# The last 64 rows of two heads in one block of 128 rows, turned by one full transpose

**Trace summary.** One profiled execution on the slowest core, in us unless ns is written; L12 is line 12 of the kernel. 1 busy time (PEld: TensorE's weight loads), 2 busy tenths in 40 slices (PEclk: granted clock), 3 DMA queues, 4 the chain that ended last, 5 costly groups with the idle time before them and its releaser, 6 DMA issues.

```text
span 942.2 us, 18036 instructions
## 1 busy us (share of the span) xinstructions
PE 919.9 (98%) x5632; PEld 818.9 (87%) x5632; DVE 480.3 (51%) x1110; ACT 417.2 (44%) x758; POOL 485.4 (52%) x729
## 2 busy tenths in 40 slices
PE   5999999999999899999999999999999999999998
PEld 4777777877777699999999999999999888888886
DVE  5888888888888543222222222222224544444443
ACT  4778777777777543322222222322323422222221
POOL 7888787888885576433333332332752333333320
PEclk9999999999999999999999999999999999999999
DMA  5435434444343010010000100100221211111101
GB/s 142 125 99 144 132 107 123 124 131 134 102 118 110 19 29 14 17 51 17 27 25 17 34 17 18 33 17 22 89 93 52 68 45 45 45 45 45 45 23 34
DMA packets 67030, 60.68 MB, mean 64 GB/s; under 512 B 13616, under 2 KB 58672, under 8 KB 66992
## 3 DMA queue, kind: packets, MB, share of 16 engines
q1 hardware_dynamic: 53424, 46.02, 17.5%
q10 hardware_dynamic: 13568, 14.16, 4.6%
HBM read 36.18 MB, written 14.16 MB: 53 GB/s over the span
## 4 chain that ended last, share of the span: by engine, by line
PE 94%; ACT 2%; DVE 1%; DMA 1%; issue 1%; POOL 0%; SPq 0%; ACTq 0%; POOLq 0%; DVEq 0%
PE rows_ps L1205 21%; PE rows_ps L1261 10%; PE bank_d L1140 9%; PE rows_ps L1157 8%; PE turn_a L1120 7%; PE turn_a L1225 5%; PE turn_b L1225 5%; PE bank_c L1225 5%; PE bank_d L1225 5%; PE bank_d L1283 5%; PE bank_c L1283 5%; PE bank_c L1108 2%; PE turn_b L1125 1%; PE turn_a L1271 1%; PE turn_b L1271 1%
## 5 line engine op out<-in xcount | busy, mean ns | idle before, releaser
L456 POOL TENSOR_TENSOR act_l<-gate,act_h 128x384 fp32r<-128x384 f32 x96 | 97.2, 1013 | 224.1 <-ACT act_h L983 224.1
L1205 PE MATMUL rows_ps<-x_parts,wi_h 128*128 128x384 f32 x768 | 210.7, 335 | 0.0
L763 DVE TENSOR_TENSOR gate<-rows_ps,half_relu 128x384 f32<-128x384 f32 x96 | 53.5, 558 | 274.3 <-ACT half_relu L979 274.3
L1205 PEld LDWEIGHTS rows_ps<-x_parts,wi_h 128*128 128x128 f32 x768 | 140.1, 188 | 0.9 <-issue 0.9
L1205 PE MATMUL rows_ps<-x_parts,wi_l 128*128 128x384 f32 x384 | 128.3, 334 | 0.0
L703 DVE SCALAR_TENSOR_TENSOR probs<-rows_ps,thresh,probs 128x576 f32<-128x576 f32 x144 | 117.4, 815 | 16.9 <-ACT probs L890 15.8
L890 ACT ACTIVATE probs<-rows_ps,row_max 128x576 f32<-128x576 f32 x144 | 106.8, 742 | 34.1 <-DVE row_max L697 33.3
L979 ACT ACTIVATE half_relu<-rows_ps,halves 128x384 f32<-128x384 f32 x96 | 55.8, 581 | 147.5 <-PE rows_ps L1205 147.4
L697 DVE TENSOR_REDUCE row_max<-rows_ps 128x1 f32<-128x576 f32 x144 | 107.9, 752 | 24.8 <-PE rows_ps L1157 21.2
L1157 PE MATMUL rows_ps<-k_t,q_t 128*128 128x288 f32 x640 | 115.9, 316 | 3.2 <-DVE q_t L685 1.8
L494 POOL TENSOR_SCALAR probs<-probs,row_inv 128x576 f32<-128x576 f32 x144 | 107.4, 746 | 2.8 <-issue 1.5
(11 more groups left out here) (141 smaller groups left out, 1869.8 us busy)
## 6 DMA issues: line engine op xcount, KB each, us to landing
q_t<-q_t SPq DMA_DIRECT2D x30, 320.0 KB, 4.3
stage<-in_moe_w_in SPq DMA_DIRECT2D x24, 256.0 KB, 2.9
q_raw<-in_q SPq DMA_DIRECT2D x16, 256.0 KB, 2.6
k_raw<-in_k SPq DMA_DIRECT2D x16, 256.0 KB, 2.6
v_raw<-in_v SPq DMA_DIRECT2D x16, 256.0 KB, 2.7
wo_raw<-in_moe_w_out SPq DMA_DIRECT2D x8, 512.0 KB, 3.9
y_raw<-x_scratch SPq DMA_DIRECT2D x16, 256.0 KB, 2.8
out<-y_out ACTq DMA_DIRECT2D x16, 256.0 KB, 2.3
```

The source lines that it names most:

```text
L456: pool.tensor_tensor(dst, src, rounded.bitcast(F32), ALU.subtract).then_inc(done, 1)
L1205: ins = pe.matmul(rows_ps[:, 0, m % 2, 0:CH], w[:, t, P * f:P * f + P], x[:, e, t, :], start=(i == 0), stop=(i == len(jobs) - 1))
```

**Timings so far.**

| what | before |
|---|---|
| device time, median of 3 | 943.86 us |
| the profiled execution | 944.0 us, its span 942.2 us |
| PE busy | 919.9 us, 98% |
| PEld busy | 818.9 us, 87% |
| DVE busy | 480.3 us, 51% |
| ACT busy | 417.2 us, 44% |
| POOL busy | 485.4 us, 52% |
| granted TensorE clock | 1.00 |
| PE's share of the chain that ended last | 94% |

**Reference program.**

```python
scores = scale * np.matmul(q, k.transpose(0, 1, 3, 2))        # q, k, v: (4, 8, 576, 64) f32
thresh = np.max(scores, axis=-1, keepdims=True) - tau
scores = np.where(scores >= thresh, scores, -1000000000.0)
attn = np.exp(scores - np.max(scores, axis=-1, keepdims=True))
attn = attn / (np.sum(attn, axis=-1, keepdims=True) + 1e-09)
x = np.matmul(attn, v)                                        # then to (2304, 512)
h = x @ w_in                                                  # 512 -> 2048
g = np.where(h >= 1, h, np.where(h <= -1, 0.0, (h + 1) ** 2 / 4.0))
x2 = g @ w_out                                                # 2048 -> 512
h2 = x2 @ w2_in                                               # 512 -> 1024
solu = h2 * softmax(h2)
out = (layernorm(solu) * g_ln) @ w2_out                       # 1024 -> 512
```

**Change tried.** The last 64 rows of head 0 and of head 1 are loaded into one block, head 0 on partitions 0 to 63 and head 1 on partitions 64 to 127, by two transfers where there was one. That block is kept under head 0; head 1 has four blocks left to split. The unit of the ends is two transposes of 128 rows (one for Q, one for K) where it was four of 64 rows (one for each head of each). The columns in the bank are the same as before. The zeroing of the unused half of the raw ends goes, and with it two counts of a semaphore.

```diff
-        PADS = 6
+        PADS = 4
...
+            def load_side(dst, src, p, loaded):
+
+                sp.dma_start(dst[:, :, 0:FULL, :],
+                             src[p, :, 0:FULL * P, :].rearrange("h (p t) d -> p h t d", t=FULL)).then_inc(loaded, 16)
+                for h in range(2):
+                    sp.dma_start(dst[REM * h:REM * h + REM, 0, FULL, :], src[p, h, FULL * P:S, :]).then_inc(loaded, 16)
+
...
-                    load_rows(q_raw, q_p, p, q_loaded)
+                    load_side(q_raw, q_p, p, q_loaded)
...
-                    load_rows(k_raw, k_p, p, k_loaded)
+                    load_side(k_raw, k_p, p, k_loaded)
...
             def split_hi(dst, src, loaded, split, d, e, h):
-                need(pool, loaded, 64, d, 32 * (e + 1))
+                need(pool, loaded, 96, d, 48 * (e + 1))
                 need(pool, qk_turned, 2 * UNITS, d, UNITS * (e - 1))
-                hi(dst[:, e, h, :, 0, :], src[:, h, :, :], split)
+                n = NB if h == 0 else FULL
+                hi(dst[:, e, h, 0:n, 0, :], src[:, h, 0:n, :], split)
 
             def split_lo(dst, src, split, d, e, h, n):
                 need(pool, split, 8, d, 4 * e + n)
-                lo(dst[:, e, h, :, 1, :], src[:, h, :, :], dst[:, e, h, :, 0, :], split)
+                b = NB if h == 0 else FULL
+                lo(dst[:, e, h, 0:b, 1, :], src[:, h, 0:b, :], dst[:, e, h, 0:b, 0, :], split)
...
-            for raw in (q_raw, k_raw):
-                dve.memset(raw[REM:P, :, FULL, :], 0.0).then_inc(pads_zeroed, 1)
...
-            dve.wait_ge(k_loaded, 32)
+            dve.wait_ge(k_loaded, 48)
             for h in range(2):
-                split_first(k_s[:, 0, h, :, 0, :], k_s[:, 0, h, :, 1, :], k_raw[:, h, :, :], 2 * h, k_split)
+                b = NB if h == 0 else FULL
+                split_first(k_s[:, 0, h, 0:b, 0, :], k_s[:, 0, h, 0:b, 1, :], k_raw[:, h, 0:b, :], 2 * h, k_split)
...
                 else:
-                    pe.sem_inc(waits_met, 1)
-                    for n, (split, h) in enumerate([(q_s, 0), (q_s, 1), (k_s, 0), (k_s, 1)]):
-                        ins = pe.transpose(bank[:, REM * n:REM * n + REM], source(split, h, FULL, REM),
-                                           ident[0:REM, 0:REM])
+                    for n, split in enumerate((q_s, k_s)):
+                        ins = pe.transpose(bank[:, P * n:P * n + P], source(split, 0, FULL, P), ident[:, :])
                 ins.then_inc(qk_turned, 1)
```

**Effect.** The kernel needs nearly the same time, 0.4% less.

The changed kernel takes 940.42 us (median of 7 runs, 939.77 to 941.59) where the kernel before takes 943.86 us (943.24 to 945.07). Run again beside the experiments it took 940.65 us against 943.87 us, ratio 0.9967 (0.9956 to 0.9978).

What follows compares the result with a forecast made beforehand. The prediction took TensorE to bound attention once the pipeline is filled. From 943.9 us it took 2.6 us for fewer transposes and added 0.4 us for transfers at the start, giving 941.7 us, between 940.8 and 943.3 us.

Steps and rivals of the forecast that it cites:

- TensorE bounds attention: Attention stage, pipeline filled: TensorE is busy 35.33 of every 36 us, so shortening its queue should come off the end.
- halving the transposes: TensorE, ends of Q and K: two full transposes (0.22 us) for four short (0.39 us) save 2.6 us over 15 pairs.
- the smaller splits of GpSimd: GpSimd, second head: splits shrink from 320 to 256 columns, about a tenth; not the bound, so counted as nothing.
- the added transfers: Loads of Q and K: hidden once the pipeline is filled, but at the start a net +0.4 us.
- the strongest way to be slower: Start and TensorE: added transfers cost 0.74 us each in series, TensorE's saving becomes waiting for copies; 945.4 us, slower 0.06.

**Why the prediction was wrong.**

The change replaced four transposes of 64 rows per pair of heads by two of 128 rows. I had forecast 941.7 us; it took 940.4 us. The main cause of the gain is TensorE's part of the change, and it is 4.4 us: with four transposes of 64 rows (and a marker instruction that has no share) put back in the changed kernel, and all else of it kept, the kernel took 945.01 us in place of 940.65 us. Its cause is the 64 rows: between multiplications of 128 rows they cost a wait on the way in and a dearer instruction on the way out.

- **That TensorE bounds attention, so what shortens its queue comes off the end.** Right. (I took 36 us for two pairs; they take 38.1 us, which changes no term.) Between the third and the 16th unit of the ends, 248 us of the kernel before, the changed kernel is 3.50 us shorter, and this is the sum of what its TensorE rows save.
- **That halving the transposes saves 0.17 us per pair, 2.6 us in all.** The step that failed, by its size. The unit itself fell from 0.39 to 0.22 us as forecast, but partly by luck. I had read from 0.39 us for four that a short transpose is hardly cheaper than a full one, and put the gain down to their number. The weight loads of the short ones start 0.06 us apart, those of the full ones 0.11 us, so two full ones are hardly less work than four short ones; what the change took away is the wait of 0.16 us at the unit's entry. Left out was what the unit does to its neighbour: in every second pair a tile of scores stands behind it, and took 0.74 us before and takes 0.53 us after. The 0.74 stood in the very row that I quoted, beside the 0.39; I took it for the price of the scores and didn't hold it against the other tiles of scores, which take 0.53. 15 units at 0.17 us and 8 scores at 0.21 us are 4.2 us, against 4.4 us measured. Of this, 3.9 us are read off the chain, from the third unit to the score behind the 16th; the rest lies in the filling of the pipeline or behind attention and isn't separated.
- **Why a unit of 64 rows costs its neighbour.** In the kernel before the first weight load of 64 rows waited 0.16 us at each unit from 30 us on, behind a multiplication of 128 rows, and the first load of 128 rows behind it came late too; after the change neither wait is there. Four short products of 64 rows in the place of four of 128 rows, with the same 64 columns, made the unit and the score behind it 0.31 us longer and the kernel 3.4 us slower (948.12 against 944.76 us). So it is the rows. The 64 columns have no price of their own that shows: four short products of 128 rows and the score behind them took 0.97 us, just as four transposes of 128 rows and 128 columns and their score. Neither the dropped marker instruction nor GpSimd's smaller splits has a share: four transposes of 128 rows with the marker left the score at 0.53 us, and with the smaller splits but 64 rows the stretch from the third to the 16th unit took 248.09 us, in the kernel before 248.08 us.
- The Trainium skill, "TensorEngine Tiling (Array Packing)", Tiling Modes, says that "Changing tiling mode (not just tile) drains the TensorE", and lists 64 x 128 as a mode apart from 128 x 128. By that rule the unit before pays on entry and on exit, and the trace agrees with 0.16 us of waiting on entry at each of its units from 30 us on. It also fits that the pairs in which the product with V follows gain only 0.17 us: that product lies on 64 columns, which the page lists as another mode, and its weight loads wait up to 0.2 us in both kernels. Its first load waits 0.07 us behind the unit of 64 rows and 0.17 us behind that of 128 rows, so what the unit saves on its way out is paid there.
- **That the smaller splits of GpSimd count for nothing.** Nearly right: from the kernel with the two transfers alone (945.43 us) to the one that has the smaller splits too (945.01 us) there are 0.4 us, less than the intervals are wide, and none of it once the pipeline is filled.
- **That the added transfers cost 0.4 us at the start.** Mis-sized as well, and against the other. The kernel before with the ends in two transfers, and nothing else changed, took 945.43 us, 1.56 us more than before; in the profile of the changed kernel the first score begins 1.39 us later. I had counted K 0.6 us later and 0.2 us of it given back by smaller splits of K and fewer transposes. K came 0.89 us later, as its transfer waits behind the added one of Q and is itself followed by an added one. And nothing was given back: VectorE's split of K took from 6.26 to 8.19 us before and from 7.15 to 9.24 us after, though it has a tenth less to do, since one of its operations on 256 columns took 0.70 us, where one on 320 took 0.48 to 0.49; the four copies after it took 3.15 us in place of 2.87. In another profile of the same kernel it was another of the operations that took 0.71 us.

The whole account, by kernels of one lot: 943.87 us before, +1.56 us for the second transfer, -0.42 us for the smaller splits and the dropped zeroing, -4.36 us for TensorE's part, 940.65 us. The forecast had +0.4 and -2.6. Both terms were too small, and they erred against each other; the sum missed by 1.3 us (by 1.0 us in the differences of this lot, 3.2 us gained where 2.2 were forecast), TensorE's term alone by 1.8 us. That the sum came nearer than its largest term is luck.

I had named as the strongest way to be slower that both added transfers cost their full 0.74 us in series, and that TensorE's gain turns into waits for copies. The first half is near the 1.56 us that they cost, but not by the same steps: the queue was held 0.45 and 0.51 us longer, K came 0.89 us later, and the first score 1.39 us. The other, that TensorE's gain would turn into waits for copies, did not: from 30 to 300 us TensorE waited 4.7 us for ScalarE's copies before, 5.1 us after.

**What to carry to other kernels.**

A small operation costs what it does to its neighbours too: hold the same line at different places against each other (0.53 us in one, 0.74 us behind the odd shape), and look at the weight loads for a short idle time that nothing releases. Keep one tile shape of TensorE in a stream where you can, by packing two halves into a full one; two full transposes were cheaper than four short ones, and where a tile of scores follows even four full ones were (0.97 us with the score, against 1.13 us). A transfer added to a stream that is hidden in the steady state is not hidden at the start, where each one stands in the queue ahead of all that follow.

**What was not expected of the hardware.**

Two profiles of the same changed kernel have their first score at 14.02 and at 13.90 us, but their third unit of the ends at 38.44 and 37.15 us, and end at 939.8 and 938.5 us. Nearly all of the 1.3 us between the two executions arises while the pipeline fills, between 14 and 38 us, and all after it is alike within 0.02 us up to the 16th unit. The cause is TensorE's clock. The same tiles of scores, ahead of the second unit of the ends and behind it, first profile and then second:

```profile
18.81 1.30 PE L1163 MATMUL rows_ps<-k_t,q_t 128*128 128x288 f32 x4 [0.74 <-DVE probs L711]
...
20.19 1.31 PE L1163 MATMUL rows_ps<-k_t,q_t 128*128 128x288 f32 x4
```

```profile
18.64 0.77 PE L1163 MATMUL rows_ps<-k_t,q_t 128*128 128x288 f32 x4 [1.15 <-DVE probs L711]
...
19.54 0.76 PE L1163 MATMUL rows_ps<-k_t,q_t 128*128 128x288 f32 x4
```

In the first profile every multiplication has the long duration until 26.7 us (a transpose 0.42 us), and from then on the short one (0.27 us). In the second the short durations begin at 16.8 us and are lost again from 23.6 to 27.0 us, where the granted clock is 0.50 of full speed (the third figure from the end of the line), the lower of the two levels (1.2 and 2.4 GHz):

```profile
23.60:27.00 3.40, 3.40 (x17) 3.24 (x17) 2.71 (x7) 2.20 (x4) 3.40 (x7) 0.50 0.68 164
```

The record of the granted clock begins at 26.7 us in the first profile and at 16.8 us in the second; ahead of that the durations alone tell it. So the second ran its tiles of scores and its unit near 19 us at the full clock, and its normalisation on GpSimd starts at 21.38 us where that of the first starts at 22.03 us. Up to 16.8 us TensorE did the same work in both, 0.12 us apart; why the clock rose then in one execution and not in the other stays open.

It also means that a delay at the start can come out larger or smaller than it is at the first score: the profiled execution with two transfers alone had its first score 1.35 us late and was even with the kernel before by the third unit (36.64 against 36.75 us), while the median of that kernel is 1.56 us above it. It had the short durations from 17.2 us on, the kernel before only from 24.6 us. A median of several executions can hold such differences too, and no run here separates them from what a change does at the start.
